# An expert's first weights loaded into other tiles, small tiles moved, and one load in two pieces

**Profile.** How to read it: one execution, slowest core, us unless ns; L and a number is a source line. 1 busy time by engine, 2 the same in 40 slices (tenths; PEclk the granted TensorE clock), 3 DMA queues, 4 the chain that set the end, 5 groups by cost and what they waited for, 6 DMA issues and landing times.

```text
span 487.6 us, 21398 instructions
## 1 busy us (share of the span) xinstructions
PE 446.4 (92%) x9729; PEld 322.8 (66%) x9729; DVE 236.8 (49%) x499; ACT 226.6 (46%) x408; POOL 183.8 (38%) x329
## 2 busy tenths in 40 slices
PE   4554899999999999999999999999999999999982
PEld 3323458777877878788677877777877778754442
DVE  3899677454643547344384316554353422244123
ACT  1222656454646455555364565555554564224112
POOL 1001399821388502887018881158830000000000
PEclk9975899999999999999999999999999999999997
DMA  8999503330005400065000541000094046599949
GB/s 190 386 248 305 142 3 82 79 107 5 3 15 119 132 6 3 3 132 132 4 3 4 122 118 27 4 5 3 9 387 171 3 175 196 195 416 426 423 175 372
DMA packets 21002, 64.96 MB, mean 133 GB/s; under 512 B 2352, under 2 KB 3760, under 8 KB 20016
## 3 DMA queue, kind: packets, MB, share of 16 engines
q1 hardware_dynamic: 20208, 62.71, 39.7%
q10 hardware_dynamic: 704, 0.89, 0.8%
HBM read 58.87 MB, written 4.72 MB: 130 GB/s over the span
## 4 chain that ended last, share of the span: by engine, by line
PE 83%; DMA 6%; SPq 5%; issue 2%; DVE 2%; ACT 1%; DVEq 0%
PE pB L1215 20%; PE pA L1215 20%; PE pKY L1117 5%; PE pD L1151 4%; PE pKY L1132 4%; PE pKY L1166 4%; DMA step_slab<-e_dram 3%; PE pT L1247 3%; PE pG L1247 3%; DMA arena<-kq_dram 3%; PE pD L1255 3%; SPq L366 2%; PE pT L1101 2%; PE pT L1178 2%; SPq L359 1%
## 5 line engine op out<-in xcount | busy, mean ns | idle before, releaser
L757 DVE TENSOR_TENSOR arena<-a_sb,pB 128x512 f32<-128x512 f32 x41 | 28.2, 688 | 137.6 <-PE pB L1215 134.7
L497 POOL TENSOR_TENSOR prod_p<-prep_slab 128x30 f32<-128x30 f32 (+9 forms) x150 | 75.4, 503 | 47.1 <-DVE prep_slab L826 36.1
L498 POOL TENSOR_TENSOR prep_slab<-prep_slab,prod_p 128x30 f32<-128x30 f32 (+9 forms) x150 | 81.9, 546 | 11.8
L1215 PE MATMUL pB<-whi,xhi 128*128 128x512 f32 x135 | 55.6, 412 | 0.0
L1215 PE MATMUL pB<-whi,xlo 128*128 128x512 f32 x135 | 53.3, 395 | 0.0
L1215 PE MATMUL pB<-wlo,xhi 128*128 128x512 f32 x135 | 53.1, 394 | 0.0
L1215 PE MATMUL pA<-whi,xhi 128*128 128x512 f32 x135 | 50.5, 428 | 0.0
L536 ACT ACTIVATE step_slab<-pKY 32x384 f32<-32x384 f32 x88 | 42.3, 481 | 14.9 <-PE pKY L1166 13.1
L1215 PE MATMUL pA<-wlo,xhi 128*128 128x512 f32 x135 | 46.6, 398 | 0.0
L1215 PE MATMUL pA<-whi,xlo 128*128 128x512 f32 x135 | 46.6, 397 | 0.0
L564 ACT ACTIVATE a_sb<-pA 128x512 f32<-128x512 f32 x47 | 28.1, 598 | 19.9 <-PE pA L1215 19.1
(11 more groups left out here) (287 smaller groups left out, 879.0 us busy)
## 6 DMA issues: line engine op xcount, KB each, us to landing
arena<-e_dram SPq DMA_DIRECT2D x7, 1536.0 KB, 14.3
arena<-kq_dram SPq DMA_DIRECT2D x44, 192.0 KB, 5.5
late_w<-e_dram SPq DMA_DIRECT2D x4, 1536.0 KB, 10.8
arena<-kv_dram SPq DMA_DIRECT2D x6, 768.0 KB, 5.3
arena<-kv_dram SPq DMA_DIRECT2D x24, 192.0 KB, 5.7
arena<-w3t_dram SPq DMA_DIRECT2D x2, 2048.0 KB, 20.6
arena<-w_dram SPq DMA_DIRECT2D x1, 4096.0 KB, 14.1
out_dram<-late_w SPq DMA_DIRECT2D x6, 576.0 KB, 5.5
```

Source lines behind the costliest of these rows:

```text
L497: link(nc.gpsimd.tensor_tensor(pv, a, x, ALU.mult))
L498: link(nc.gpsimd.tensor_tensor(dst, dst, pv, ALU.add))
L757: nc.vector.tensor_tensor(ab_tile(s, p)[:, half * HF:(half + 1) * HF], a_sb[:], up_bank(t, half, 1), ALU.mult).then_inc(ab_done, 1)
L1215: last = mm(up_bank(t, half, w), lhs[:, c * 128:(c + 1) * 128], rhs[:, w, c, fc], start=(k == 0), stop=(k == 3 * KC - 1))
```

**Old kernel.**

- time, median of 3 runs: 490.02 us (488.53 to 490.61)
- time of the profiled execution: 489.3 us, its span 487.6 us
- granted TensorE clock, mean: 0.973 of full speed
- PE busy: 446.4 us, 92% of the span
- DVE, ACT, POOL busy: 236.8, 226.6, 183.8 us
- chain that ended last: PE 83%, DMA 6%, issue of DMA (SPq) 5%
- PE busy, 456.8 to 469.7 us: 11.93 of 12.90 us
- DMA, 456.8 to 469.7 us: 359 GB/s

**Task.**

```python
# attention part: batch 4, heads 8, 768 positions, head size 48
for t in range(S):
    kt, vt, bt = (k_n[:, :, t], v[:, :, t], beta[:, :, t, None])
    y[:, :, t] = np.einsum('bhd,bhde->bhe', q[:, :, t], state)
    v_old = np.einsum('bhde,bhd->bhe', state, kt)
    state = state + bt[:, :, :, None] * np.einsum('bhd,bhe->bhde', kt, vt - v_old)
# x = y as 3072 rows of 384
x = (((x @ w1) * (x @ w2)) @ w3) @ w_out           # 384 -> 1024 -> 1024 -> 384
logits = x @ phi                                   # 3072 x 32 slots
slot_input = softmax(logits, axis=0).T @ x         # 32 x 384
for e in range(8):                                 # w1: 384 x 1024, w2: 1024 x 384 each
    h = np.maximum(slot_input[e] @ w1[e], 0.0)
    slot_out[e] = h @ w2[e]
return softmax(logits, axis=1) @ slot_out
```

**Modification.** The fifth expert's first weights (expert 4, counted from 0) go into three tiles: a part of the last step's keys, `TM[1]` and `PT[1]`. They are issued in three pieces of 0.5 MB after the last step's output product (`y_ps`) instead of in one of 1.5 MB after the last step's first product (`a_ps`). What had been in these tiles moves: the transposed products of the first four experts (`HT2`) and their outputs before the transpose (`h1_sbuf[0]`) go into `late_w`, where the fifth expert's weights had been, and the last step's output rows into a slab formed of two small tiles. The zeroing of `HT2` waits for `a_ps`. The second weights of the experts 0, 1, 2 and 3 lie elsewhere; those of expert 2 come in two pieces of five and three eighths, the second one after the product with w3 (`T_W3`).

```diff
--- before.py
+++ after.py
@@ -169,8 +169,9 @@
 
         ab0 = sb("ab0", [128, F])
         AB0 = [ab0[:], AB[:, 0]]
-        prod_p = sb("prod_p", [128, (C // 2) ** 2])
-        sys_s = sb("sys_s", [128, 6, C])
+        small_slab = sb("small_slab", [128, (C // 2) ** 2 + 6 * C])
+        prod_p = small_slab[:, 0:(C // 2) ** 2]
+        sys_s = small_slab[:, (C // 2) ** 2:].rearrange("p (a b) -> p a b", a=6)
         nrm = [sb(f"nrm{i}", [128, STEPS, H]) for i in range(2)]
         TM = [sb(f"TM{i}", [128, STEPS * H, C]) for i in range(2)]
         PT = [sb(f"PT{i}", [128, STEPS, H, C]) for i in range(2)]
@@ -180,7 +181,7 @@
 
         step_slab = sb("step_slab", [128, 6 * DM + 2 * H * 2 * C])
         R, Z, ST = (step_slab[:, i * 2 * DM:(i + 1) * 2 * DM].rearrange("p (a f) -> p a f", a=2) for i in range(3))
-        y_rows = [R[:, 0], region(o_kq1 + SLOT_W, DM)]
+        y_rows = [R[:, 0], small_slab[:, 0:DM]]
 
         def xs(t):
             return y_rows[t == NT - 1]
@@ -274,10 +275,10 @@
         fold_by = sys_s[:, 0]
         tail_row = sb("tail_row", [1, 3, 128])
         HT = TM[0][:].rearrange("p a b -> p (a b)")
-        HT2 = TM[1][:].rearrange("p a b -> p (a b)")
+        HT2 = late_w[:, 0:F]
 
         ht = [x.rearrange("p (c g s) -> p c g s", c=FC, g=GROUP) for x in (HT2, HT)]
-        h1_sbuf = [PT[1 - i][:].rearrange("p a b c -> p (a b c)") for i in range(2)]
+        h1_sbuf = [late_w[:, F:2 * F], PT[0][:].rearrange("p a b c -> p (a b c)")]
         h1_banks = [(pA[:], pB[:]), (pD[:, 0], pD[:, 1])]
         so_hi, so_lo = xhi, xlo
 
@@ -330,13 +331,24 @@
 
         first_pieces = [ab0[:], flat(TM[0]), flat(PT[0])]
         split_part = [late_w[:, i * SLOT_W:(i + 1) * SLOT_W] for i in range(4)]
-        room1 = {1: prep_slab[:], 2: slots[0], 3: step_slab[:, 0:SLOT_W], 4: split_part[0], 5: split_part[2],
-                 6: split_part[1], 7: split_part[3]}
-        room2 = slots[1:4] + [region(FC * F - SLOT_W - F, SLOT_W), region(o_kv1, SLOT_W)] + [room1[e] for e in (1, 2, 3)]
+        room1 = {1: prep_slab[:], 2: slots[0], 3: step_slab[:, 0:SLOT_W], 5: split_part[2], 6: split_part[1],
+                 7: split_part[3]}
+        chunks = {0: first_pieces, 4: [region(o_kq1 + SLOT_W, F), flat(TM[1]), flat(PT[1])]}
+        E2_EARLY = 5 * DM
+        room2 = [region(o_ab, SLOT_W), region(o_ab + SLOT_W, SLOT_W), None, region(SLOT_W, SLOT_W),
+                 region(o_kv1, SLOT_W)] + [room1[e] for e in (1, 2, 3)]
+        split_room = [region(o_ab + 2 * SLOT_W, E2_EARLY), region(2 * SLOT_W, SLOT_W - E2_EARLY)]
+
+        def w2_chunk(e, c):
+
+            if e == 2:
+                i = int(c * DM >= E2_EARLY)
+                return split_room[i][:, c * DM - i * E2_EARLY:(c + 1) * DM - i * E2_EARLY]
+            return room2[e][:, c * DM:(c + 1) * DM]
 
         def w1_chunk(e, c):
 
-            return first_pieces[c] if e == 0 else room1[e][:, c * F:(c + 1) * F]
+            return chunks[e][c] if e in chunks else room1[e][:, c * F:(c + 1) * F]
 
         block = ctx.enter_context(nc.Block())
 
@@ -391,8 +403,8 @@
             sp.wait_ge(y_ps, (NIT - 1) * STEPS)
             sp.dma_start(w3_late, w3.rearrange("(c p) f -> p c f", p=128)).then_inc(w3_in, 16)
 
-            def load_first(c):
-                sp.dma_start(w1_chunk(0, c), e1[0, c * 128:(c + 1) * 128]).then_inc(e1_in[0], 16)
+            def load_chunk(e, c):
+                sp.dma_start(w1_chunk(e, c), e1[e, c * 128:(c + 1) * 128]).then_inc(e1_in[e], 16)
 
             def load_e1(e):
                 sp.dma_start(room1[e].rearrange("p (c f) -> p c f", c=KC),
@@ -402,10 +414,10 @@
             sp.wait_ge(tm_done, NIT)
             load_e1(1)
             for c in range(1, KC):
-                load_first(c)
+                load_chunk(0, c)
 
             sp.wait_ge(m_ps, 2 * (NIT - 1))
-            load_first(0)
+            load_chunk(0, 0)
 
             sp.wait_ge(km_done, KM_COPIES * (NT - 1))
             load_e1(2)
@@ -417,6 +429,8 @@
 
             sp.wait_ge(y_ps, NT)
             load_e1(3)
+            for c in range(KC):
+                load_chunk(4, c)
 
             def load_e2(e):
 
@@ -428,16 +442,22 @@
                 sp.dma_start(room2[e][:, SLOT_W // 2:], w[:, SLOT_W // 2:]).then_inc(e2_end, 16)
 
             sp.wait_ge(a_ps, 2 * NT)
-            for e in (4, 5):
-                load_e1(e)
+            load_e1(5)
             sp.wait_ge(ab_ps, 2 * NT)
             for e in (6, 7):
                 load_e1(e)
 
             sp.wait_ge(m_ps, 2 * NIT)
-            for e in range(3):
-                load_e2(e)
-
+            load_e2(0)
+            load_e2(1)
+
+            def load_split(i):
+                sp.dma_start(split_room[i], e2[2].rearrange("(p c) f -> p (c f)", c=FC)[:, (0, E2_EARLY)[i]:(E2_EARLY, SLOT_W)[i]])\
+                  .then_inc(e2_in[2], 16)
+
+            load_split(0)
+            sp.wait_ge(t_pe, T_W3)
+            load_split(1)
             for e, (sem_, i) in enumerate(((t_pe, T_W3), (t_pe, T_WO), (h1_ps, 1), (h1_ps, 1), (h1_ps, 1)), 3):
                 sp.wait_ge(sem_, i)
                 load_e2(e)
@@ -504,10 +524,10 @@
             for n in range(NIT):
                 prep(n, n % 2, n // 2)
 
-            pool.wait_ge(xr_done, NT)
-            nc.gpsimd.memset(TM[1][:], 0.0).then_inc(ht_zero, 1)
+            pool.wait_ge(a_ps, 2 * NT)
+            nc.gpsimd.memset(HT2, 0.0).then_inc(ht_zero, 1)
             pool.wait_ge(h1_ps, 1)
-            nc.gpsimd.memset(TM[0][:], 0.0).then_inc(ht_zero, 1)
+            nc.gpsimd.memset(HT, 0.0).then_inc(ht_zero, 1)
 
 
         @block.scalar
@@ -1493,7 +1513,7 @@
             def experts_up(i, between=None):
                 for g in range(GROUP):
                     e = i * GROUP + g
-                    pe.wait_ge(e1_in[e], 16 * KC if e == 0 else 16)
+                    pe.wait_ge(e1_in[e], 16 * KC if e in chunks else 16)
                 if i == 1:
                     pe.wait_ge(cx_done, NIT)
                 for c in range(KC):
@@ -1519,14 +1539,13 @@
 
             def expert_down(e):
 
-                pe.wait_ge(e2_in[e], 16)
+                pe.wait_ge(e2_in[e], 32 if e == 2 else 16)
                 pe.wait_ge(h1t_done, 2 * GROUP * (e // GROUP + 1))
-                w = room2[e].rearrange("p (c f) -> p c f", c=FC)
                 for c in range(FC):
                     g = c % 4
                     if e == NE - 1 and c == 4:
                         pe.wait_ge(e2_end, 16)
-                    last = mm(pY[32 * g:32 * g + 32, 0:DM], ht[e // GROUP][:, c, e % GROUP], w[:, c, :],
+                    last = mm(pY[32 * g:32 * g + 32, 0:DM], ht[e // GROUP][:, c, e % GROUP], w2_chunk(e, c),
                               start=(e == 0 and c < 4), stop=(e == NE - 1 and c >= 4), skip_group_check=True)
                 if e == NE - 1:
                     last.then_inc(so_ps, 1)
```

**After the run.** The kernel needs nearly the same time, 0.36% less.

The changed kernel takes 487.44 us (median of 20 runs) beside 489.82 us for the kernel before (20 runs): ratio 0.9964, 95% interval 0.9949 to 0.9979, so 1.76 us less (1 - 0.9964 = 0.36% of 489.82), with 1.0 to 2.5 us inside the interval. (The medians themselves differ by 2.38 us, which lies inside it too; the text goes by the ratio.) The profiled execution took 488.3 us, its span 486.6 us.

What follows compares the result with a forecast made beforehand. The prediction took the saturated DMA stream of twelve expert weights as the bound, with TensorE's six second products almost as late. These limit the gain to 1.3 us: 490.0 - 1.3 = 488.7 us, between 487.2 and 490.3.

Steps and rivals of the forecast that it cites:

- The 17 us that the chain of waits put on the last transfer: Last expert-weight transfer, landing at 469.7 us: its 17 us in the chain are length, not what can be won.
- The predicted 1.3 to 1.4 us of gain: End of the experts' second products: six without a wait end at 469.2 us instead of 470.57, all an earlier landing returns.
- The last landing would come 3.75 us earlier: End of the weight stream: eleven loads instead of twelve, one load being 3.75 us, so the landing is near 466 us.
- the bubble at 451 us: Release of the last three second weights at 451.3 us: stream may run dry about 1 us, leaving landing 2.7 us early.
- near 420 GB/s up to the landing: DMA queue from about 422.8 us to 469.7 us: an unbroken stream of twelve 1.5 MB weights near 420 GB/s.
- The earlier landing would be out of TensorE's way: Second products from 461.22 us: with the earlier landing, six of 1.30 us each run without a wait, ending at 469.2 us.
- Split load, moved rows, products and outputs, the later zeroing: The change's other parts: the split costs nothing of itself; memset and new places of rows, products, outputs are off the path.
- the split is what keeps the stream fed past 440 us: Weight stream: splitting the third expert's second weights keeps it fed past 440 us; no cost of itself.
- Slower by contention in the last step: Last step, 411 to 421 us: 1.5 MB more disturbs its dense engine chain, about 492 us; chance of slower 0.06.

**Why the prediction was right, and which step of it failed.**

The main cause: before the change the last of twelve expert weights of 1.5 MB landed just after TensorE could have used it, and held the end of the experts' second products. The change starts one of the twelve about 10 us earlier, into slices in which the queue was idle. Counted from the issue of the last three second weights (at 451.3 us before and 451.7 us after), the last landing came 16.3 us later instead of 18.4, and the second products ended 17.9 us later instead of 19.3: 1.4 us earlier. The times say 1.76 us (1.0 to 2.5), and 1.4 lies within. With the whole change in place and only that load issued late again, the ratio to the kernel before was 1.0007 (0.9981 to 1.0033) and the end 19.4 us; with no tile moved and one load of the stream left out, it was 0.9969 (0.9942 to 0.9995) and 18.3 us. So the issue time pays, and the new tiles and pieces only make it possible. Three further variants of the changed kernel, with one load less, one second product less, or both, ended after 18.0, 18.5 and 17.8 us, all earlier than 19.3, but their ratios of 0.9978, 0.9993 and 0.9987 have intervals that reach 1.000: the ends in the traces carry the account more than the times do.

- **The 17 us that the chain of waits put on the last transfer are length, not gain: right.** TensorE had waited 0.97 us for it, and with the wait gone its own six products of 1.3 us in a row fill the place (7.92 us without a gap, in the one execution of the changed kernel that was traced). The predicted 1.3 to 1.4 us of gain met 1.4 us in the trace and 1.0 to 2.5 us in the times; 488.7 us was forecast, 487.44 us measured, in the range.
- **The last landing would come 3.75 us earlier, at 466 us, or still 2.7 us earlier if the stream ran dry for 1 us: wrong.** It came at 468.0 us, 2.1 us earlier by the count above. The load itself is 3.75 us of the stream, but a gap opened that the prediction did not have: one load instead of two now stood ahead of the seventh expert's first weights, whose tile comes free only at about 426 us, and in the 3 us behind 426.2 us the queue moved 242 GB/s instead of 423, a loss of 1.3 us. The prediction looked for the bubble at 451 us, behind a later release; it came at the first release after the moved load. That 1.3 us and the 2.1 us add up to 3.4 of the 3.75 us; where the rest went stays open. The stream was also not near 420 GB/s up to the landing: in the last 2.1 us before it, from 467.6 us on, the kernel before moved 73 GB/s.
- **The earlier landing would be out of TensorE's way: only by a little.** TensorE needs the last half 17.0 us after the issue; in the profiled execution it landed after 16.3 us. The four other kernels with a shortened stream landed after 16.9 to 17.5 us, three of them past those 17.0 us. With one second product (1.3 us) left out of the changed kernel TensorE waited 1.01 us for the landing and ended after 18.5 us, so nothing was won; in the kernel before the same removal gave nothing either (ratio 0.9994), as it should where the landing rules. So the prediction had the right limit for the traced execution, but with 0.7 us to spare and not the 2 us or so that follow from its numbers (a landing at 466 to 467 us, needed half a product before 469.2 us). The error did not cost the forecast much, since both limits lie within a microsecond; that was partly luck. That an earlier landing is worth nothing more was not shown: no variant landed earlier than 16.3 us.
- **Split load, moved rows, products and outputs, the later zeroing: free, as said.** The kernel with all of them and the late issue is as fast as the one before, within its interval (0.9981 to 1.0033). That the split is what keeps the stream fed past 440 us, as the prediction had it, is not shown: from 436 to 451 us the changed kernel moved 418 GB/s, and the kernel before with one load less and no split moved 422 GB/s in the same stretch (434.3 to 449.3 us there).
- **Slower by contention in the last step: did not come.** With the three new transfers between 411 and 420 us, the step's chain of TensorE kept its pieces: from the transposes at 410.60 us to the issue at 451.30 us it was 40.70 us before, from those at 410.99 to 451.70 us it was 40.71 us after.

The saturated stream ran at 422 GB/s before (429.0 to 451.3 us) and at 419 GB/s after the change (429.2 to 451.6 us). The Trainium skill (DMA: Bandwidth & Descriptors, "Where 436 GB/s comes from") puts the ceiling of the ports at 435 GB/s, and the trace agrees with a stream near it. The same section says that about 358 GB/s bind a load from HBM; the 419 and 422 GB/s measured here with one core at work are above that, and the measurement decides.

What limits the landing now was found by leaving out the one load that stands just ahead of the seventh expert's first weights, the sixth expert's: counted from the issue of the seventh expert's weights, the last landing came after 42.4 and 42.6 us without that load, and after 41.8, 42.9 and 43.0 us with it (the changed kernel, the kernel before with one load less, and the changed kernel with one product less). Ten loads stand behind that release, and where the queue has run out ahead of it, they set the landing, not what went before. In the kernel before, with two loads in front and no gap, it was 469.68 - 425.76 = 43.9 us. Executions of shortened streams land between 16.3 and 17.5 us after the issue of the last three, with one trace of each kernel. Part of that is the rate: over the 22.4 us up to that issue the queue moved 411 GB/s in the changed kernel with one product less and 419 in the changed kernel, 0.18 MB or 0.4 us of the 1.2 us between their landings. In the changed kernel with one load less only some 6 KB were still to come after the 16.3 us in which the changed kernel's last load had landed, and yet its landing was 0.8 us later. Why the rate and the last packets differ stays open.

**What to carry to other kernels.**

When a transfer is taken out of the front of a full queue, walk through the releases that follow and ask at each whether enough stands in the queue to reach it; the first one that runs dry gives back part of what was moved. A long transfer in the chain of waits is not worth its length: sum up the work without waits of the engine behind it, and expect the gain to stop where the two meet. Count positions from an event just ahead of the stretch when single executions differ by more than the effect.

**What was not expected of the hardware.**

Two executions whose kernels are the same up to the second products near 460 us, the changed one and the one with one second product less, reached the issue of the last three weights at 451.70 and 447.66 us. Between 24 and 37 us the granted clock of TensorE was 0.51 in the first, about the lower level of 1.2 GHz, and 0.93 in the second, mostly the higher one of 2.4 GHz; between 61 and 400 us it was 1.00 in both. In the 24 us ahead of it TensorE had been busy 12.00 us in the first and 13.02 us in the second, both at a clock of 1.00. The windows of the first and of the second:

```profile
0.00:24.00 24.00, 12.00 (x382) 7.95 (x386) 14.39 (x44) 4.77 (x9) 1.59 (x11) 1.00 0.92 290
24.00:37.00 13.00, 9.99 (x61) 4.57 (x61) 11.93 (x32) 3.04 (x6) 0.00 (x0) 0.51 1.06 257
```

```profile
0.00:24.00 24.00, 13.02 (x376) 8.94 (x376) 14.66 (x44) 4.01 (x7) 1.60 (x11) 1.00 0.92 294
24.00:37.00 13.00, 9.85 (x181) 5.29 (x183) 11.90 (x32) 4.17 (x7) 0.00 (x0) 0.93 1.06 251
```

The two were 0.45 us apart at the load issued at 32.99 and 32.54 us, and 2.55 us apart at the next one, issued at 79.69 and 77.14 us; the other 1.5 us of the 4.0 us came later, at a granted clock of 1.00. So most of it arises between 33 and 80 us, in and behind the stretch of the lower clock, but that the clock is the cause was not tested. Such differences between executions are larger than the effect of the change.
